# First head's numerators as three products of rounded halves in pairs 1 to 8, minus key products one pair later, numerators behind q's projection

### Which function is being tuned?

```python
def phi(x):
    proj = np.einsum('bhsd,df->bhsf', x, w_phi)
    proj = proj - np.max(np.abs(proj), axis=-1, keepdims=True)
    return np.concatenate([np.exp(proj), np.exp(-proj)], axis=-1)
q_p, k_p = (phi(q), phi(k))
kv = np.einsum('bhsf,bhsd->bhfd', k_p, v)
z = np.sum(k_p, axis=2)
num = np.einsum('bhsf,bhfd->bhsd', q_p, kv)
den = np.einsum('bhsf,bhf->bhs', q_p, z)[..., None] + 1e-06
return (num / den).astype(np.float32)
```

### What was edited?

In pairs 1 to 8 the first head's numerators are formed from rounded halves of `qT_phi` (split by ScalarE and GpSimd) and of `kv` (split by VectorE and GpSimd), three products for each sign and half of the positions. In all pairs but the first and last, the product of the minus key features with the values moves to the next pair, between the two projections; the numerators move behind the queries' projection, the second head's first. The keys' maximum is taken in two parts, the first while the projection still runs. VectorE and ScalarE take their work in an order to match. Some waits and the order of two loads are adapted.

```diff
+            def kv_low(p):
+                pool.wait_ge(kv_hi_ok, p)
+                nc.gpsimd.tensor_tensor(kv_lo[:, :, :, :], kv[:, :, 0:2, :], kv_hi[:, :, :, :].bitcast(F32), ALU.subtract
+                                        ).then_inc(kv_lo_ok, 1)
+            def q_low(p):
+                for sign in range(2):
+                    pool.wait_ge(qT_hi_ok, 2 * p + sign - 1)
+                    nc.gpsimd.tensor_tensor(qT_lo[:, sign, :], qT_phi[:, sign, 0:seq],
+                                            qT_hi[:, sign, :].bitcast(F32), ALU.subtract).then_inc(qT_lo_ok, 1)
...
-            with pool.Fori(1, X_PREP) as p:
+            with pool.Fori(2, X_PREP) as p:
+                q_low(p - 1)
                 split_lo(p + 1, 0)
+                kv_low(p - 1)
                 split_lo(p + 1, 1)
...
+            def q_high(p):
+                act.wait_ge(qT_phi_ok, 2 * p + 1)
+                for sign in range(2):
+                    nc.scalar.activation(qT_hi[:, sign, :], qT_phi[:, sign, 0:seq], ACT.Copy).then_inc(qT_hi_ok, 1)
...
-            def pair(p, prepare=0):
+            def pair(p, prepare=0, rounded=False):
+                if rounded:
+                    q_high(p - 1)
+                split_hi(p + 1, 0)
                 q_features(p - 1, 1)
-                split_hi(p + 1, 0)
...
                 k_features(p)
-                keep_num(p - 1, 0)
-                keep_num(p - 1, 1)
                 split_hi(p + 1, 1)
+                if used(p - 1):
+                    keep_num(p - 1, 1)
+                    keep_num(p - 1, 0)
...
+            def subtract_key_max(p):
+                proj = groups_of(proj_ps)
+                for some, ready, n, done in ((slice(0, tiles), half_proj_ok, p, half_max_ok),
+                                             (slice(tiles, groups), proj_ok, 2 * p + 1, max_ok)):
+                    dve.wait_ge(ready, n)
+                    nc.vector.tensor_reduce(row_max[:, 0, some], proj[:, some, :], AX_X, ALU.max, apply_absolute_value=True
+                                            ).then_inc(done, 1)
+                dve.wait_ge(half_max_ok, p)
+                dve.wait_ge(max_ok, 2 * p + 1)
+                dve.wait_ge(qT_ok, 2 * p)
+                nc.vector.tensor_tensor(u[:, :, :], proj, row_max[:, 0, :].unsqueeze(2).to_broadcast([P, groups, feat]),
+                                        ALU.subtract).then_inc(u_ok, 1)
...
+                if rounded:
+                    dve.wait_ge(kv_sb_ok, 2 * (p + 1))
+                    nc.vector.tensor_copy(kv_hi[:, :, :, :], kv[:, :, 0:2, :]).then_inc(kv_hi_ok, 1)
...
-            def pair(p, final=False):
-                subtract_max(p, 0)
+            def pair(p, final=False, rounded=False):
+                subtract_key_max(p)
                 if used(p - 1):
+                    keep_kv(p - 1, rounded)
+                    invert(p - 2, 1)
                     normalise(p - 2)
                 subtract_max(p, 1)
                 invert(p - 1, 0)
-                keep_kv(p)
-                if not final:
-                    invert(p - 1, 1)
+                if final:
+                    keep_kv(p)
...
+            def rounded_numerators(p):
+                pe.wait_ge(kv_lo_ok, p)
+                pe.wait_ge(qT_lo_ok, 2 * p)
+                for half in range(2):
+                    cols = slice(half * n_half, (half + 1) * n_half)
+                    last = product(nums(0)[:, half, :],
+                                   [(kv_hi[:, sign, :, :].rearrange("p a c -> p (a c)"),
+                                     kv_lo[:, sign, :, :].rearrange("p a c -> p (a c)"),
+                                     qT_hi[:, sign, cols], qT_lo[:, sign, cols]) for sign in range(2)])
+                last.then_inc(num_ok, 1)
...
-            def pair(p, final=False):
+            def second_pair():
+                project(1, 0)
+                transpose_q(0, 1)
+                numerators(0, 0)
+                project(1, 1)
+                numerators(0, 1)
+                key_values(1, 0)
+                transpose_q(1, 0)
+
+            def pair(p, final=False, rounded=False):
                 project(p, 0)
                 transpose_q(p - 1, 1)
-                numerators(p - 1, 0)
+                key_values(p - 1, 1)
+                project(p, 1)
                 numerators(p - 1, 1)
-                project(p, 1)
+                if rounded:
+                    rounded_numerators(p - 1)
+                else:
+                    numerators(p - 1, 0)
                 key_values(p, 0)
-                key_values(p, 1)
-                if not final:
+                if final:
+                    key_values(p, 1)
+                else:
                     transpose_q(p, 0)
```

More of the change, by code:

```diff
@@ L151, in build @@
             qT_phi = sb("qT_phi", [P, 2, groups * P])
+            qT_hi = sb("qT_hi", [P, 2, seq], F32R)
+            qT_lo = sb("qT_lo", [P, 2, seq], F32R)
+            kv_hi = sb("kv_hi", [P, 2, 2, head_dim], F32R)
+            kv_lo = sb("kv_lo", [P, 2, 2, head_dim], F32R)
             words = 6 * seq_cols + (2 * tiles + 2) * kv_cols + 6 * feat + groups * (2 + 5 * feat)
+            words += 4 * seq + 8 * head_dim
             sb("to_last_slot", [P, 2 * d_model + 3 * HALF + 14 * block_cols + 8 * d_model - words])
@@ L203, in build @@
         proj_ok = sem("proj_ok")
+        half_proj_ok = sem("half_proj_ok")
+        half_max_ok = sem("half_max_ok")
         max_ok = sem("max_ok")
@@ L209, in build @@
         qT_phi_ok = sem("qT_phi_ok")
+        qT_hi_ok = sem("qT_hi_ok")
+        qT_lo_ok = sem("qT_lo_ok")
+        kv_hi_ok = sem("kv_hi_ok")
+        kv_lo_ok = sem("kv_lo_ok")
         num_ok = sem("num_ok")
@@ L340, in load_raw_down @@
                     sp.wait_ge(qk_lo_ok, 2 * n_pairs - 1)
+                    sp.wait_ge(num_ok, 2 * last_pair)
                 else:
@@ L387, in _ @@
                 load_qk(p, 0)
+                load_qk(p, 1)
                 load_v(p - 1)
-                load_qk(p, 1)
             load_raw_up(2)
@@ L483, in _ @@
             split_lo(1, 1)
-            with pool.Fori(1, X_PREP) as p:
+            split_lo(2, 0)
+            split_lo(2, 1)
+            with pool.Fori(2, X_PREP) as p:
+                q_low(p - 1)
                 split_lo(p + 1, 0)
+                kv_low(p - 1)
                 split_lo(p + 1, 1)
             for p in range(X_PREP, last_pair):
+                if p == X_PREP:
+                    q_low(p - 1)
                 split_lo(p + 1, 0)
+                if p == X_PREP:
+                    kv_low(p - 1)
                 at = p - X_PREP
@@ L555, in keep_num @@
                     act.wait_ge(xT_ok, p)
-                act.wait_ge(num_ok, 2 * p + h + 1)
+                act.wait_ge(num_ok, 2 * p + 2 - h if used(p) else h + 1)
                 rows = rows_of(h)
@@ L674, in pair @@
                 k_features(p)
-                keep_num(p - 1, 0)
-                keep_num(p - 1, 1)
                 split_hi(p + 1, 1)
+                if used(p - 1):
+                    keep_num(p - 1, 1)
+                    keep_num(p - 1, 0)
+                else:
+                    keep_num(0, 0)
+                    keep_num(0, 1)
                 q_features(p, 0)
@@ L690, in _ @@
             with act.Fori(2, X_PREP + 1) as p:
-                pair(p)
+                pair(p, rounded=True)
             for p in range(X_PREP + 1, last_pair):
@@ L695, in _ @@
             k_features(last_pair)
+            keep_num(last_pair - 1, 1)
             keep_num(last_pair - 1, 0)
-            keep_num(last_pair - 1, 1)
             w_split(2, 0)
@@ L840, in normalise_last, with keep_kv @@
                 nc.vector.tensor_tensor(rows, rows, last_den, ALU.mult).then_inc(xT_ok, 1)
-            def keep_kv(p):
+            def keep_kv(p, rounded=False):
                 dve.wait_ge(kv_ok, 2 * (p + 1))
@@ L979, in _ @@
             pair(1)
-            with dve.Fori(2, n_pairs - 1) as p:
+            with dve.Fori(2, X_PREP + 1) as p:
+                pair(p, rounded=True)
+            with dve.Fori(X_PREP + 1, last_pair) as p:
                 pair(p)
@@ L1075, in project @@
                     cols = slice(t * P, (t + 1) * P)
-                    product(of[:, t * 2 * feat:(t + 1) * 2 * feat],
-                            [(qk_hi[:, w, cols], qk_lo[:, w, cols], w_bd_hi[:, 0:2 * feat], w_bd_lo[:, 0:2 * feat])])
+                    last = product(of[:, t * 2 * feat:(t + 1) * 2 * feat],
+                                   [(qk_hi[:, w, cols], qk_lo[:, w, cols], w_bd_hi[:, 0:2 * feat], w_bd_lo[:, 0:2 * feat])])
+                    if w == 0 and t == tiles // 2 - 1:
+                        last.then_inc(half_proj_ok, 1)
                 last = product(of[:, tiles * 2 * feat:groups * feat],
@@ L1146, in transpose_q @@
                     if used(p):
-                        pe.wait_ge(den_ok, 4 * p)
+                        pe.wait_ge(den_ok, 4 * p - 2 if used(p - 1) else 4)
```

(8 more changed lines are left out.)

### What does the profiler show before the change?

One profiled execution on the slowest core, in us unless ns is written; L12 is line 12 of the kernel. 1 busy time (PEld: TensorE's weight loads), 2 busy tenths in 40 slices (PEclk: granted clock), 3 DMA queues, 4 the chain that ended last, 5 costly groups with the idle time before them and its releaser, 6 DMA issues.

```text
span 958.1 us, 14653 instructions
## 1 busy us (share of the span) xinstructions
PE 953.4 (100%) x5796; PEld 892.4 (93%) x5796; DVE 561.3 (59%) x581; ACT 453.1 (47%) x618; POOL 91.9 (10%) x68
## 2 busy tenths in 40 slices
PE   9999999999999999999999999999999999999998
PEld 9999999998999999999999999999999999999997
DVE  5888889867787544355435486756644344433232
ACT  5666688765445433234423365453633234333332
POOL 2222287710000000000000000000000000000000
PEclk9999999999999999999999999999999999999999
DMA  5222233373676755363536137575777363555411
GB/s 176 82 82 79 73 81 82 123 316 115 263 259 254 292 222 223 141 240 132 233 139 246 67 153 276 223 271 218 287 286 290 139 238 133 234 201 227 165 45 66
DMA packets 46035, 176.57 MB, mean 184 GB/s; under 512 B 23456, under 2 KB 24096, under 8 KB 33696
## 3 DMA queue, kind: packets, MB, share of 16 engines
q1 hardware_dynamic: 45840, 175.65, 49.6%
q10 hardware_dynamic: 144, 0.20, 0.1%
HBM read 124.98 MB, written 50.86 MB: 184 GB/s over the span
## 4 chain that ended last, share of the span: by engine, by line
PE 99%; DVE 0%; ACT 0%; issue 0%; ACTq 0%; POOL 0%; POOLq 0%
PE out_ps L1220 42%; PE up_ps L1193 37%; PE qn_ps L1162 6%; PE kv_ps L1135 6%; PE proj_ps L1065 5%; PE qn_ps L1151 2%; PE kv_ps L1138 1%; PE qn_ps L1272 0%; PE kv_ps L1119 0%; DVE g_lo L931 0%; PE proj_ps L1101 0%; DVE row_max L793 0%; DVE u L796 0%; ACT k_phi L540 0%; DVE h_up L958 0%
## 5 line engine op out<-in xcount | busy, mean ns | idle before, releaser
L1220 PE MATMUL out_ps<-g_hi,d_ring 128*128 128x512 f32 (+1 forms) x1536 | 378.2, 336 | 0.1
L1193 PE MATMUL up_ps<-xo_hi,w_ring 128*128 128x384 f32 x1344 | 359.1, 336 | 0.0
L1220 PEld LDWEIGHTS out_ps<-g_hi,d_ring 128*128 128x128 f32 x1536 | 268.5, 189 | 30.3 <-DVE g_lo L931 0.4
L1220 PE MATMUL out_ps<-g_lo,d_ring 128*128 128x512 f32 (+1 forms) x768 | 257.9, 336 | 0.0
L1193 PEld LDWEIGHTS up_ps<-xo_hi,w_ring 128*128 128x128 f32 x1344 | 245.1, 188 | 1.7 <-issue 1.3
L1193 PE MATMUL up_ps<-xo_lo,w_ring 128*128 128x384 f32 x672 | 225.3, 335 | 0.0
L1220 PEld LDWEIGHTS out_ps<-g_lo,d_ring 128*128 128x128 f32 x768 | 145.4, 189 | 15.2
L637 ACT ACTIVATE taps<-up_ps 128x384 f32<-128x384 f32 x144 | 69.7, 484 | 120.0 <-PE up_ps L1193 119.8
L1193 PEld LDWEIGHTS up_ps<-xo_lo,w_ring 128*128 128x128 f32 x672 | 126.1, 188 | 0.1
L958 DVE TENSOR_TENSOR h_up<-taps,up_ps 128x384 f32<-128x384 f32 x48 | 26.6, 554 | 163.8 <-PE up_ps L1193 163.8
L931 DVE TENSOR_TENSOR g_lo<-t_up,g_hi 128x1536 fp32r<-128x1536 f32 x48 | 84.4, 1759 | 50.9 <-ACT g_hi L630 50.9
(11 more groups left out here) (100 smaller groups left out, 943.5 us busy)
## 6 DMA issues: line engine op xcount, KB each, us to landing
w_ring<-up_split SPq DMA_DIRECT2D x32, 1792.0 KB, 7.6
d_ring<-down_split SPq DMA_DIRECT2D x32, 1024.0 KB, 9.4
up_split<-w_ring SPq DMA_DIRECT2D x16, 1792.0 KB, 6.7
down_split<-d_ring SPq DMA_DIRECT2D x16, 1024.0 KB, 8.8
qk_raw<-qk SPq DMA_DIRECT2D x31, 320.0 KB, 3.0
w_raw<-w_up SPq DMA_DIRECT2D x16, 512.0 KB, 8.6
d_raw<-w_down SPq DMA_DIRECT2D x16, 512.0 KB, 6.8
v_ones<-v SPq DMA_DIRECT2D x16, 320.0 KB, 3.6
```

Of the source, the lines that this page charges most:

```text
L1193: last = nc.tensor.matmul(up_ps[:, bank, 0:HALF], w_ring[:, q % RING, s, cols], o[:, b, k, :], start=(first and m == 0), stop=(m == 5), sk ...
L1220: last = nc.tensor.matmul(out_ps[:, at:at + piece.stop - piece.start], d_ring[:, q % RING, s, r, cols], g[:, q % 2, r, piece], start=(i == ...
```

### How fast was the old version?

| | |
|---|---|
| median of 3 runs | 959.55 us (959.49 to 959.75) |
| profiled execution: time / span | 959.9 / 958.1 us |
| busy: PE | 953.4 us (100%) |
| busy: PEld | 892.4 us (93%) |
| busy: DVE (VectorE) | 561.3 us (59%) |
| busy: ACT (ScalarE) | 453.1 us (47%) |
| busy: POOL (GpSimd) | 91.9 us (10%) |
| chain that ended last | PE 99% |
| granted TensorE clock | 1.00 |

### Faster or slower?

Run time went up by 1.1%.

The kernel after takes 970.38 us (median of 4 runs, 970.14 to 970.52) against 959.52 us before in the same job: a ratio of 1.0112, 95% interval 1.0095 to 1.013. It is slower by 10.9 us, where 2 us less had been forecast. The profiled execution has a span of 968.7 us, against 958.1.

The account below looks back on a forecast made before the run. TensorE, busy for all 12.35 us of a pair, was taken as the bound. From 959.55 us, less 3.5 for rounding, plus 1.5 for waits on VectorE, came 957.5 us, range 955.4 to 959.8.

Parts of the forecast that it names:

- TensorE bounds the stage.: In a pair of 12.35 us TensorE is busy all 12.35, VectorE 10.5, ScalarE 8.6; only TensorE's stream or waits count.
- Rounding saves 0.3 to 0.5 us in a pair, taken as 3.5 us in all.: First head's numerators: 12 rounded products (1.44 to 1.58 us) replace four two-pass f32 products (about 1.9 us).
- VectorE's answer to keys' projection makes TensorE stand still by 0.1 us, 1.5 us in all.: Between keys' and q's projections: VectorE needs about 2.6 us where transposes and one kv product leave 2.5, in 15 pairs.
- The added copies fit in VectorE's idle time; the cast costs 0.35 us.: Added copies, 1.4 us on ScalarE and 0.35 on VectorE, fit in idle time, though VectorE comes near the period.
- The other side: VectorE late by 0.4 us in each of 15 pairs, 962 us.: VectorE's queue, inversion ahead of first half maximum, comes late: +6 - 3.5, about 962 us; slower by over 0.2%: 0.12.
- the strongest rival: Follow-ups' rival: VectorE's queue length and order cost the time; GpSimd's late query split changes nothing, 967 to 969 us.

### Why was the prediction wrong?

The kernel became slower, 970.38 us against 959.52 (ratio 1.0112, interval 1.0095 to 1.013), where 957.5 us had been predicted. The main cause is that GpSimd holds VectorE. In pairs 2 to 9 the new cast of `kv_hi` (the rounded half of `kv`), from SBUF to SBUF, starts while GpSimd subtracts the next keys' halves, and takes 1.43 us where it takes 0.29 us alone. The loop through VectorE's queue has become the longest, TensorE's transposes wait for its subtraction in 8 pairs, and a pair takes 13.28 us. With GpSimd's subtractions for the next pair's keys and queries cut to a tenth of their columns and VectorE's program untouched, pairs 2 to 8 took 12.22 us each and the kernel 962.14 us; in pair 9 of the same execution, where they were whole, the cast took 1.50 us and the pair 13.24 us. That is 8.2 of the 10.9 us, of which 7.4 lie in these seven pairs (92.98 against 85.55 us by starts) and 0.4 ahead of them, in the open difference told below.

Step by step:

- *TensorE bounds the stage.* True before: 12.35 of 12.35 us busy. It stopped being true after the change, where it is busy for 12.47 of 13.29 us in a rounded pair.
- *Rounding saves 0.3 to 0.5 us in a pair, taken as 3.5 us in all.* The mechanism held, but 3.5 us was too much: with nothing held, a pair takes 12.24 us rounded and 12.54 us unrounded in the same order, 0.30 us or 2.4 us in eight pairs. Twelve rounded products took 1.81 us from their first start to the next group's, neighbours 0.13 us apart.
- *VectorE's answer to keys' projection makes TensorE stand still by 0.1 us, 1.5 us in all.* The right order of size, but the new order costs more than that wait: 12.54 against 12.355 us, 0.18 us in a pair. By starts, in the unrounded order with nothing held, the two kv products grew by 0.10 us together; queries' projection and numerators took 5.66 us (1.73 and 3.93) against 5.58 us. That the first is the wait for VectorE fits, as in the kernel after the subtraction ends 0.12 us before the next weight load (96.07 and 96.19 us), but it was not tried by itself.
- *The added copies fit in VectorE's idle time; the cast costs 0.35 us.* This is the step that failed. The busy times were added up per engine, as if two engines never held each other. The cast was put at 0.35 us, and it took 1.43 us, four times that, because of what GpSimd did at that moment. Nor was the idle time there in this order: with GpSimd's two subtractions cut, TensorE's transposes start 0.34 us after VectorE's subtraction ends (85.56 and 85.22 us), and when they wait for it they start 0.13 us after it (91.23 and 91.10 us). So 0.2 us could be lost for nothing, against 0.9 us in the kernel before (87.36 and 86.33 us), and the hold took 1.1 us. The place was wrong as well: the large wait of TensorE is ahead of the queries' transposes, not between the projections.
- *The other side: VectorE late by 0.4 us in each of 15 pairs, 962 us.* It was late by some 0.8 us in eight pairs, for another reason than the inversion ahead of its maximum.

The trace before already held the warning:

```profile
67.34 1.54 POOL L445 TENSOR_TENSOR qk_lo<-qk_raw,qk_hi 128x640 fp32r<-128x640 f32 x1 [3.71 <-ACT qk_hi L521]
...
68.47 1.03 DVE L828 TENSOR_TENSOR xT<-num,den 128x576 f32 x1
```

The multiplication `xT<-num,den` took 1.03 us at 68.47 us, while GpSimd's operation ran from 67.34 to 68.88 us; over all 15 instances it took from 0.75 to 2.40 us. There that cost TensorE nothing, since VectorE was busy for only 10.5 of 12.35 us.

The Trainium skill, page "SBUF — State Buffer", section "Who interferes with whom", states that a VectorE copy or cast in a mode that uses both ports, or an instruction with two SBUF inputs, shares a port pair with GpSimd, and that whichever issues first holds it for the whole instruction. The traces agree on both kinds, though no row names a mode: the cast took 1.43 against 0.29 us and the multiplication of two SBUF tiles 2.02 against 0.76 us, while the same values, cast from PSUM in two halves, took 0.28 us a half beside a running GpSimd operation.

Moving the collision does not remove it. With GpSimd's key subtraction put after the low part of `kv`, the cast fell to 0.29 us, but the multiplication behind it rose to 2.17 us and the kernel took 971.3 us. With `kv_hi` written out of PSUM, the multiplication rose to 1.64 us and the kernel took 968.03 us. Even the new order without any rounding took 966.93 us, with the multiplication at 2.02 us. A queue of VectorE that is too long by itself, the strongest rival, is ruled out: with `kv_hi` out of PSUM, one wait on GpSimd alone, so that its query subtraction starts after the multiplication, took the kernel from 968.03 to 961.51 us, with VectorE's work and order unchanged; 6.1 of these 6.5 us lie in pairs 2 to 9. The same wait took the new order without rounding from 966.93 to 963.2 us.

The kernel with `kv_hi` out of PSUM and that wait is still 2.1 us slower than before (961.51 against 959.43 us, ratio 1.0019, interval 1.001 to 1.0029), and above the upper end of the predicted range, 959.8 us. So the hold was not the only thing that the prediction missed. To the first feed-forward product it is +2.45 us (200.90 against 198.45): about 0.9 us less in pairs 2 to 9, 0.9 us more in pairs 11 to 14, and about 1.0 and 0.2 us more in pairs 1 and 15, once the 2.06 us of the kv product that moved out of the first and into the last are taken off. Pair 10 adds 1.3 us: TensorE waits 1.04 us for GpSimd's low halves of the queries, because GpSimd starts the feed-forward sums later than before, once the multiplication is done (119.4 us), and they stand ahead of its splits. The prediction put pair 1 and pair 10 at nothing.

One part stays open. In three of the seven profiled executions of changed kernels, the kernel after among them, the first transposes start at 13.9 to 14.2 us, in the other four at 13.1 to 13.2, as before (13.23). There the first projection's products follow one another more slowly. Pair 1 gives part of it back: pair 2 starts at 24.83 us in the kernel after and at 24.3 to 24.4 us in those four. So it is 0.4 to 0.5 us of the 10.9, and no run isolated it.

### What carries over to other kernels?

Before moving an operation on VectorE or GpSimd, mark which of VectorE's operations read two SBUF tiles or copy from SBUF to SBUF, and lay them against GpSimd's spans: busy times of the two engines cannot simply be added up. Where they meet on a loop that is nearly full, read the source from PSUM or make GpSimd wait for the operation that must not be held; here, shifting GpSimd's work only moved the collision to the next such operation. And an operation that varies in length between its instances in the old trace (0.75 to 2.40 us here) is worth explaining before its engine is given more work.

### What did the runs show of the hardware?

- Both held operations end at a fixed distance from the end of the GpSimd operation that ran when they started: the cast 0.15 us after it, the multiplication 0.61 to 0.62 us after it in three kernels (103.50 and 102.88; 100.70 and 100.08; 99.99 and 99.38 us), whatever its start. A GpSimd operation that follows at once is not waited for: in the kernel before, the multiplication that started at 155.38 us ended at 157.78 us, 0.62 us after the one that ended at 157.16 us, while the next ran from 157.12 to 159.45 us. Maxima, subtractions and copies that read PSUM kept their length beside GpSimd, and so did the inversion from SBUF to SBUF (1.94 us).
- The hold seems to go the other way as well. The GpSimd operation that follows such a multiplication's holder is longer in the trace by 0.5 us: the key split that began at 178.99 us in the kernel after, with the held multiplication (178.23 to 179.66 us) still to finish, took 2.07 us where others take 1.55 us. This is read off the traces alone; no run tried it by itself.
- The multiplication directly behind the inversion whose result it needs waits 0.42 us; in the order before, where other work stood between them, that wait did not exist.
- Two groups of products that differ in shape cost more or less by what follows them: the same 16 f32 passes took 3.67 us by starts ahead of a projection, which then took 1.91 us, and 3.93 us ahead of kv products.
